# A state without its zero blocks, multiplied with keys first and queries second, in one program for both parts

**Profiler page.** The page is one execution under the profiler, slowest core; times in us unless marked ns, Lnnn a source line. Parts: engine busy times, 40 slices in busy tenths (PEclk is TensorE's granted clock), DMA queues, the critical chain, the costliest instruction groups (busy, mean ns, idle before and its releaser), DMA issues. The chain is left out here.

```text
span 1121.7 us, 22317 instructions
## 1 busy us (share of the span) xinstructions
PE 1062.9 (95%) x9684; PEld 880.3 (78%) x9684; DVE 693.3 (62%) x1264; ACT 469.7 (42%) x892; POOL 121.5 (11%) x86
## 2 busy tenths in 40 slices
PE   5886788899999999999999989999999999999998
PEld 5875567678888888788788868888888888888886
DVE  8977869877876877677444456564454544445443
ACT  6145255455545544544444456542333333233322
POOL 1512332210000000000000025210000000000000
PEclk8898899899999999999999999999999999999999
DMA  8035545575556555555555458400000000000000
GB/s 302 1 115 188 181 151 188 162 231 168 170 157 199 160 168 168 159 162 161 155 157 170 128 172 291 142 15 1 29 1 29 1 1 29 1 29 1 29 1 28
DMA packets 43888, 128.89 MB, mean 115 GB/s; under 512 B 5264, under 2 KB 5904, under 8 KB 43792
## 3 DMA queue, kind: packets, MB, share of 16 engines
q1 hardware_dynamic: 43792, 127.48, 36.2%
HBM read 110.17 MB, written 17.30 MB: 114 GB/s over the span
## 5 line engine op out<-in xcount | busy, mean ns | idle before, releaser
L1328 DVE SCALAR_TENSOR_TENSOR gf<-ua,ub 128x512 f32<-128x512 f32 x96 | 66.5, 693 | 196.1 <-ACT ub L1289 196.1
L528 PE MATMUL ybank<-ghi,wpair 128*128 128x512 f32 x240 | 102.9, 429 | 10.6 <-DVE ghi L1000 9.2
L513 PE MATMUL HB<-xhi,wpair 128*128 128x512 f32 x240 | 99.2, 413 | 3.7 <-DVE xlo L990 3.7
L997 DVE TENSOR_TENSOR gf<-ua,HB 128x512 f32<-128x512 f32 x80 | 54.7, 683 | 74.2 <-ACT ua L730 73.5
L529 PE MATMUL ybank<-ghi,wpair 128*128 128x512 f32 x240 | 96.1, 401 | 0.0
L728 ACT ACTIVATE ua<-HB 128x512 f32<-128x512 f32 x80 | 47.7, 596 | 114.4 <-PE HB L515 114.0
L514 PE MATMUL HB<-xlo,wpair 128*128 128x512 f32 x240 | 94.7, 395 | 0.0
L515 PE MATMUL HB<-xhi,wpair 128*128 128x512 f32 x240 | 94.7, 394 | 0.0
L1333 DVE TENSOR_TENSOR glo<-gf,ghi 128x512 fp32r<-128x512 f32 x112 | 89.9, 803 | 3.9
L1288 ACT ACTIVATE ua<-HB 128x512 f32<-128x512 f32 x48 | 28.7, 598 | 141.4 <-PE HB L1240 141.4
L1253 PE MATMUL ybank<-ghi,w2hi 128*128 128x512 f32 x216 | 84.1, 389 | 0.0
(11 more groups left out here) (197 smaller groups left out, 2381.4 us busy)
## 6 DMA issues: line engine op xcount, KB each, us to landing
wpair<-wsplit SPq DMA_DIRECT2D x160, 384.0 KB, 3.2
kc<-chain_in SPq DMA_DIRECT2D x24, 896.0 KB, 5.5
wraw<-w_mlp SPq DMA_DIRECT2D x32, 384.0 KB, 4.6
wsplit<-wpair SPq DMA_DIRECT2D x16, 768.0 KB, 5.1
kblk<-k_block SPq DMA_DIRECT2D x6, 768.0 KB, 5.9
out_t<-x SPq DMA_DIRECT2D x6, 768.0 KB, 3.3
kg<-gram_in SPq DMA_DIRECT2D x16, 256.0 KB, 3.2
x<-gram_in SPq DMA_DIRECT2D x2, 768.0 KB, 6.2
```

The costliest lines, as they stand in the source:

```text
L513: e.matmul(hbank[F % 2][:, :], wh[:, 0, c], xhi[x][:, k, :], start=k == 0, stop=False)
L528: e.matmul(ybank[k][:, :], wh[:, 1, c], ghi[F % 2][:, :], start=f == 0, stop=False)
L1328: e.scalar_tensor_tensor(gi[:, :], ua[i][:, :], 6.0, ub[i][:, :], ALU.min, ALU.mult)\
```

**Timings so far.**

| what | before |
| --- | --- |
| time, median of three runs | 1123.05 us |
| the profiled execution, its own time | 1123.47 us |
| its span in the profile | 1121.7 us |
| PE busy (matmuls) | 1062.9 us, 95% |
| DVE busy | 693.3 us, 62% |
| ACT busy | 469.7 us, 42% |
| POOL busy | 121.5 us, 11% |
| granted clock of TensorE, mean | 0.98 |

**Task.**

```python
def _attn_ref(q, k, v, beta):
    k_n = k / (np.linalg.norm(k, axis=-1, keepdims=True) + 1e-06)
    state = np.zeros((B, H, D, D), dtype=np.float32)      # B, H, S, D = 4, 8, 768, 48
    for t in range(S):
        kt, vt, bt = (k_n[:, :, t], v[:, :, t], beta[:, :, t, None])
        y[:, :, t] = np.einsum('bhd,bhde->bhe', q[:, :, t], state)
        v_old = np.einsum('bhde,bhd->bhe', state, kt)
        state = state + bt[:, :, :, None] * np.einsum('bhd,bhe->bhde', kt, vt - v_old)
    return y

def _moe_ref(x, w_in, w_out):                              # first MLP, 3072 tokens
    h = x @ w_in
    g = np.where(h >= 1, h, np.where(h <= -1, 0.0, (h + 1) ** 2 / 4))
    return g @ w_out

def _moe2_ref(x, w_in, w_out):                             # second MLP
    h = x @ w_in
    return (h * np.clip(h + 3.0, 0.0, 6.0) / 6.0) @ w_out
```

**Patch.**

`Sst` keeps only the diagonal blocks, 192 elements a batch in place of 384. `state_product` makes 32 matmuls of 48 x 64 by 48 x 48 in place of 8 of 112 x 128 by 112 x 96: first 16 with the keys, in couples of the lower and the upper partitions, each written to its own partitions and signalled at their end, then 16 with the queries, which land on the other half of the partitions. The first bank of a room holds what comes from the lower rows, the second what comes from the upper ones. The readers (`output`, the subtraction, `output_and_state`) follow this layout, and the addition to the state becomes one operation on 112 partitions. The two blocks become one: each engine's program of the first part is a function that the second block's program calls first, and ScalarE, VectorE and GpSimd then wait for `xt_lo` to reach 24.

```diff
-        Sst = cb("Sst", [128, B, NP * 2 * D])
+        Sst = cb("Sst", [128, B, PW])
...
-        block = chain_ctx.enter_context(nc.Block())
-
-        @block.sync
-        def _(e):
+        def chain_sync(e):
...
-        @block.tensor
-        def _(e):
+        def chain_tensor(e):
...
                 P, rows = rooms(q)[0], rows_of(q)
-                for i in range(2):
-                    for p in range(NP):
-                        m = e.matmul(P[:, i, 2 * D * p:2 * D * (p + 1)],
-                                     rows[i][0:KR, 128 * p:128 * p + 128],
-                                     Sst[0:KR, (2 * q + i) % B, 2 * D * p:2 * D * (p + 1)], start=p == 0, stop=True,
-                                     skip_group_check=True)
-                m.then_inc(st_mm, 1)
+
+                def part(of_keys):
+
+
+                    for i in range(2):
+                        for p in range(NP):
+                            for half, a in enumerate((0, 64)):
+                                t = a if of_keys else 64 - a
+                                o, c = PW * i + D * p, 2 * C * p + t
+                                m = e.matmul(P[t:t + 64, half, o:o + D], rows[i][a:a + D, c:c + C],
+                                             Sst[a:a + D, (2 * q + i) % B, D * p:D * p + D], start=i == p == 0,
+                                             stop=True, skip_group_check=True)
+                    return m
+
+                part(True).then_inc(st_mm, 1)
+                part(False)
...
                         for a in (0, 64):
-                            b = 64 - a
-                            c = 2 * D * p + (D if a else 0)
-                            m = e.matmul(P[b:b + 64, i, c:c + D], mt[a:a + 64, NP * i + p, :],
+                            b, c = 64 - a, PW * i + D * p
+                            m = e.matmul(P[b:b + 64, a // 64, c:c + D], mt[a:a + 64, NP * i + p, :],
                                          us[a:a + 64, i, D * p:D * p + D], start=q < 2, stop=True,
                                          skip_group_check=True)
...
-                for a, lo in ((64, 0), (0, D)):
-                    src = P[a:a + 64, :, 0:2 * PW].rearrange("p i (u c) -> p i u c", c=2 * D)[:, :, :, lo:lo + D]
-                    m = e.activation(yt[a:a + 64, :, :].rearrange("p i (u d) -> p i u d", d=D), src, ACT.Copy)
+                for half, a in enumerate((64, 0)):
+                    m = e.activation(yt[a:a + 64, :, :], P[a:a + 64, half, 0:2 * PW].rearrange("p (i c) -> p i c", i=2),
+                                     ACT.Copy)
...
-                    src = rooms(q)[0][a, :, 0:2 * PW].rearrange("p i (u c) -> p i u c", c=2 * D)
+                    src = rooms(q)[0][a, half, 0:2 * PW].rearrange("p (i c) -> p i c", i=2)
                     rs = Rs2 if second(q) else Rs
-                    m = e.tensor_tensor(rs[a, :, :].rearrange("p i (u d) -> p i u d", d=D),
-                                        v[a, :, :].rearrange("p i (u d) -> p i u d", d=D),
-                                        src[:, :, :, D * half:D * half + D], ALU.subtract)
+                    m = e.tensor_tensor(rs[a, :, :], v[a, :, :], src, ALU.subtract)
...
-                for a, c in ((0, 0), (64, D)):
-                    st = Sst[a:a + D, b:b + 2, :].rearrange("p i (u c) -> p i u c", c=2 * D)[:, :, :, c:c + D]
-                    m = e.tensor_tensor(st, st, rooms(q)[1][a:a + D, 0:2 * PW].rearrange("p (i u d) -> p i u d", i=2, d=D),
-                                        ALU.add)
+                st = Sst[0:KR, b:b + 2, :]
+                m = e.tensor_tensor(st, st, rooms(q)[1][0:KR, 0:2 * PW].rearrange("p (i c) -> p i c", i=2), ALU.add)
...
+        def chain_done(e):
+
+            e.wait_ge(xt_lo, NQ)
+
         @block.sync
         def _(e):
+            chain_sync(e)
...
         @block.tensor
         def _(e):
+            chain_tensor(e)
...
         @block.scalar
         def _(e):
+            chain_scalar(e)
+            chain_done(e)
```

More of the change, by code:

```diff
@@ L621, in _, with chain_scalar @@
             units_to(2 * NF * (NG - 1))
-        @block.scalar
-        def _(e):
+        def chain_scalar(e):
             own = [0]
@@ L805, in _, with chain_vector @@
             units_to(2 * NF * (NG - 1) - 1)
-        @block.vector
-        def _(e):
+        def chain_vector(e):
             own = [0]
@@ L1089, in _, with chain_gpsimd @@
             units_to(2 * NF * (NG - 1) - 1)
-        @block.gpsimd
-        def _(e):
+        def chain_gpsimd(e):
             own = [0]
@@ L1314, in _ @@
         def _(e):
+            chain_vector(e)
+            chain_done(e)
             def split_x(tile):
@@ L1342, in _ @@
         def _(e):
+            chain_gpsimd(e)
+            chain_done(e)
             def split_w(L):
```

**Predicted.** The prediction took TensorE to bound the kernel nearly everywhere, with VectorE and TensorE chained in the start phase. Its terms, +3 -3.7 -1.5 -1 = -3.2 us, gave 1119.9 us; it predicted 1120.0, range 1116.0 to 1124.5.

**After the run.** Run time went down by 0.6%.

The kernel after takes 1116.39 us, the median of four runs (1115.0 to 1116.87), against 1122.97 us before (four runs, 1122.35 to 1123.23). The ratio is 0.994, with a 95% interval of 0.9923 to 0.9957: 6.6 us faster.

A forecast was written before the change was run, and what follows sets the result against it.

The forecast's parts named there:

- the break between the two parts: Between first and second part: one program removes 2.14 us idle and 1.6 us of slow matmul starts, -3.7 us.
- The product: State product in each step: 64 short records take 1.87 to 2.14 us against 1.85; +3 us over 20 steps.
- VectorE's two terms: Early signal and single state addition: -1.5 us in the start phase, -1 us from shorter TensorE waits in later steps.
- The forecast's other way out: State product: 35 ns per record makes 2.27 us, +8.5 us in 20 steps, no start gain, 1127 us; slower had 0.16.
- The start phase: Start phase, paced by the VectorE and TensorE chain: early signal and single addition save -1.5 us for two rounds.
- One microsecond for shorter waits of TensorE on VectorE: Later steps, which have slack: the few waits of TensorE on VectorE may shrink by 1 us.

**Why the prediction came out on the right side, with the product's term wrong.**

The kernel went from 1123.0 to 1116.4 us. The main cause is the end of the break between the two parts, 4.2 of the 6.6 us; the second is that the product of the state with keys and queries, together with the masked product behind it, takes 0.27 us less of TensorE in an ordinary step, 2.3 us over the stage. The forecast was 1120.0 us, a gain of 3.1 us, about half of what came; that it is not further off is in part luck. The product came out 5.3 us better than forecast (-2.3 in place of +3) and the break 0.5 us better, and VectorE's two terms (-2.5 together) were not there to be seen (-0.2 up to 221 us).

**The break between the two parts, predicted as -3.7 us, is right.** The forecast took 2.14 us of idle time between the two programs and eight matmuls starting 0.43 us apart in place of 0.23. From the start of the last matmul of the first part to the end the kernel took 467.1 us before and 462.9 us after. With one program alone, in the kernel before, that stretch took 463.4 us and the whole 3.5 us less; with the two blocks put back in the kernel after it took 467.0 us. The granted clock in the stretch from 640 to 660 us was 0.94 before and 1.00 after; it was 0.50 from 657.8 us on for 3.4 us, which is 1.2 GHz in place of 2.4, and that is the part beside the idle time. The fall goes with the pause: the six kernels with one program have neither here, the two with two blocks have both.

**The product, predicted as +3 us, is the step that failed.** The forecast priced 64 short records by a neighbour that multiplies on diagonal quarters alone (1.07 us for 32), and so at 1.87 to 2.14 us against 1.85. Here a diagonal quarter of the array takes its rows and writes its columns on the same half, a crossed one on opposite halves. The forecast had another row before it, 64 records of a crossed and then a diagonal product in 1.60 us, and took half of it as a lower bound for the queries. That row holds a cheaper second product (its pairs of records follow each other after 45 ns) and an overlap where the two meet, and the overlap is what the forecast missed. A couple, on the lower and the upper rows, takes 58.3 ns for each pair of its records; but where a run of diagonal couples meets a run of crossed ones, some couples run on all four quarters at once.

The product after the change has one such seam within it and one at its end, against the masked product. With the queries first the second seam is gone and the window, from the large matmul ahead to the one behind, is 3.08 us in place of 2.89, where the kernel before had 3.16. The seam within the product is worth 0.15 us (1.72 us where 32 pairs at 58.3 ns are 1.87). Without both seams the window would be 3.23 us, an estimate from these numbers: 0.07 us more than before, within the 0.02 to 0.29 forecast, so it is the seams that turned the sign.

With keys and queries in turn the whole product is seam, 0.97 us for the 64 records, and the kernel takes 1105.1 us. So behind 260 us the step's window fell by 0.27 us twelve times where the forecast had it rise; only the three windows with no masked product behind, and so with one seam less, rose, by 0.20 us each. That adds to -2.6 us, of which the stage shows -2.3. The forecast's other way out, 35 ns a record and 1127 us, did not come.

The Trainium skill, in its page TensorEngine Tiling (Array Packing), section Key Properties, says that different tiles of the array can load weights and multiply in parallel; its section Available Configurations counts four tiles of 64x64. The kernel with keys and queries in turn agrees: four at a time cost the 58 ns of two.

**The start phase, predicted as -1.5 us by the early signal and the single addition to the state, did not gain.** The first large matmul came at 102.51 us in place of 101.89. VectorE's subtraction did come 1.9 us earlier, at 75.81 us (77.55 us with both helps taken away), but TensorE then stood still for 2.87 us, with nothing in the profile to wait for, ahead of the last two records of the second product; in the profile this stop is part of the chain that leads to the first large matmul. The granted clock from 60 to 102 us was 0.84, against 0.91 before. All six kernels with the product of 64 records stop within this second product, by 1.1 to 2.9 us, and the two with the old product do not; the queue of instructions carries 85 packets in all six and 76 in the two. That more code causes the stall fits both facts, but no run changed the amount of code by itself, so the cause stays open. Such stops are not new with the change: all eight kernels also stand still at about 64 us and seven of them at 70 us, 3.1 to 4.4 us together, and for 1.2 us between 448 and 462 us.

**One microsecond for shorter waits of TensorE on VectorE is not shown as a sum, though both helps are seen at single places.** Between the first large matmul and 221 us the stretch is 0.8 us shorter after (118.8 us in place of 119.6). That proves nothing by itself, as it was 117.8 us with the one program alone and the old state. Splitting the addition to the state in two, with the signal behind the queries, gave 1119.0 us, and TensorE's wait for `xlo` ahead of a masked product was 3.7 us in place of 1.5, where the late signal alone left it at 1.5. So the single addition helps. Moving only the signal back behind the queries cost nothing that the whole time shows (1112.5 us, ratio 0.9926), but with it, the addition split or not, two steps behind 221 us took 0.3 us longer each, 0.5 to 0.7 us together, as `ghi` came later from VectorE.

What stays open is the stretch ahead of 221 us. It ended at 221.45 us before, at 218.94 us with one program alone and at 211.9 to 223.1 us in the others. The granted clock goes with part of this: from 60 to 221 us it was 0.93 before, 0.90 after, and 0.94 with the late signal alone and with the queries first, which reached this point at 216.2 and 214.2 us. Kernels with the same product show the same step windows to 0.01 us, and with one program the stretch behind the first part agrees within 0.6 us; what is ahead of 221 us moves by several, and it covers effects of one or two microseconds in the whole time. How large the help for VectorE and the harm of the stall are within the 6.6 us cannot be told.

**What to carry to other kernels.**

Price small matmuls from a place where the same mix of array quarters follows one another, not from a run on one kind of quarter, and look where diagonal and crossed ones meet: taking them in turn brought the 64 records from 1.72 us (queries, then keys) down to 0.97 here. A boundary between two programs cost more than its idle time here, 4.2 us for 2.1 idle: TensorE was the limit, and its granted clock was 0.50 for 3.4 us behind the boundary. When whole times move by more than the effect, compare windows between two fixed instructions.

**What the runs showed of the hardware that was not expected.**

Two fp32 matmuls of 48 x 64 by 48 x 48 on different rows and columns of the array start 7 ns apart and cost 58 ns together for each of their two records. Four on all four quarters also cost 58 ns, although they share their rows two by two: 64 records in 0.97 us, where the order of queries, then keys took 1.72 us.

TensorE stood for 1.1 to 2.9 us in the middle of a run of matmuls of which the first had long read the same tiles. The granted clock was one half for 3 to 10 us about and behind this stop, in the kernel after for the 10 us from 79 to 89 us. In the kernel after these are the stretches below (us, PE busy with records, granted clock, share of DMA, GB/s); the same two windows of the kernel before had 0.91 and 0.93.

```profile
60.00:102.00 42.00, 33.50 (x739) 0.84 0.39 122
102.00:221.00 119.00, 96.61 (x1200) 0.92 0.55 188
```
